# Late attention steps: transposes of x, products and transposes of queries of three neighbouring steps in one place

### What does this kernel compute?

```python
# q, k, v: (4, 8, 576, 64); d_model 512, d_ff 1536, 2304 tokens
kv = np.einsum('bhsd,bhse->bhde', k, v)
out = np.einsum('bhsd,bhde->bhse', q, kv)
rms = np.sqrt(np.mean(out * out, axis=-1, keepdims=True) + 1e-06)
attn = out / rms * g_norm
x = attn.transpose(0, 2, 1, 3).reshape(2304, 512)

x = (x @ w_a) * (x @ w_b) @ w_out            # first layer
return (sigmoid(x @ w_gate) * (x @ w_val)) @ w_out2   # second layer
```

### Which lines change?

One table, `LATE_AT`, gives the places 4, 10, 14, 18, 21, 25, 29, 32, 36, 40, 43, 47, 51 and 55. At each, TensorE transposes `x` of step `s - 1`, then does the products of step `s`, then transposes the queries of step `s + 1` (the first place has no transposes of x, the last two no queries, the last one no products). Before, the queries of a step stood one product ahead of its `attend`, and its `transpose_x` four to six products behind (mostly four), sometimes at the same place as another step's piece. The jobs of keys times values of the last batch stand together at place 15 and no longer at 13 and 14. ScalarE's order at a place becomes root, write_x, square, copy_q. Nothing that is computed changes.

```diff
--- before.py
+++ after.py
@@ -86,10 +86,12 @@
     PRODUCTS_FIRST = ((0, 0), (1, 0), (0, 3), (0, 2), (0, 1), (0, 4), (0, 6), (0, 5))
 
 
-    KV_LATE_AT = {1: (2, 0), 2: (2, 1), 13: (3, 0), 14: (3, 1)}
-    QUERY_AT = {4 + 15 * n // 4 + 2 * (n == 3): LATE + n for n in range(ALL_STEPS - LATE)}
-    ATTEND_AT = {k + 1: s for k, s in QUERY_AT.items()}
-    X_AT = {k + (6 if k == 11 else 5): s for k, s in QUERY_AT.items()}
+    KV_LATE_AT = {(2, 0): 1, (2, 1): 2, (3, 0): 15, (3, 1): 15}
+
+    LATE_AT = (4, 10, 14) + tuple(18 + 37 * n // 10 for n in range(11))
+    QUERY_AT = {k: LATE + n + 1 for n, k in enumerate(LATE_AT[:-2])}
+    ATTEND_AT = {k: LATE + n for n, k in enumerate(LATE_AT[:-1])}
+    X_AT = {k: LATE + n for n, k in enumerate(LATE_AT[1:])}
 
     OUT_FROM = 8
     X_AT_FIRST = min(X_AT.values())
@@ -200,7 +202,10 @@
 
         def late_batch(k):
 
-            return max((b for at, (b, group) in KV_LATE_AT.items() if group == HEAD_GROUPS - 1 and at <= k), default=0)
+            return max((b for (b, group), at in KV_LATE_AT.items() if group == HEAD_GROUPS - 1 and at <= k), default=0)
+
+        def kv_copied_at(k):
+            return [b for (b, group), at in KV_LATE_AT.items() if group == HEAD_GROUPS - 1 and at == k - 1]
 
         def before_in_bank(place, s):
             return max((i for i in range(s) if place(i) == place(s)), default=-1)
@@ -906,7 +911,7 @@
                     pe.wait_ge(kv_loaded[2 * group + c], 32 * (b + 1))
                 if b >= EARLY_BATCHES:
 
-                    at = [k for k, job in KV_LATE_AT.items() if job == (b, group)][0]
+                    at = KV_LATE_AT[b, group]
                     pe.wait_ge(qT_ready, max([LATE] + [s + 1 for k, s in QUERY_AT.items() if k < at]))
                     pe.wait_ge(x_ready, max([X_AT_FIRST] + [s + 1 for k, s in X_AT.items() if k < at]))
                 elif b or group:
@@ -965,18 +970,19 @@
             def late(v, i):
 
                 k = 7 * v + i
-                if k in KV_LATE_AT:
-                    keys_times_values(*KV_LATE_AT[k])
+                if k in X_AT:
+                    if late_batch(k):
+                        pe.wait_ge(kv_odd_ready, kv_copies(late_batch(k), HEAD_GROUPS - 1))
+                    transpose_x(X_AT[k])
+                if k in ATTEND_AT:
+                    attend(ATTEND_AT[k])
                 if k in QUERY_AT:
                     if late_batch(k):
                         pe.wait_ge(kv_even_ready, kv_copies(late_batch(k), HEAD_GROUPS - 1))
                     transpose_q(QUERY_AT[k])
-                if k in ATTEND_AT:
-                    attend(ATTEND_AT[k])
-                if k in X_AT:
-                    if late_batch(k):
-                        pe.wait_ge(kv_odd_ready, kv_copies(late_batch(k), HEAD_GROUPS - 1))
-                    transpose_x(X_AT[k])
+                for job, at in KV_LATE_AT.items():
+                    if at == k:
+                        keys_times_values(*job)
 
             def product(tau, v, i):
                 u = unit(tau, v)
@@ -1164,6 +1170,7 @@
             transpose_q(7)
             product(0, 0, 4)
             attend(7)
+            transpose_q(8)
             product(0, 0, 6)
             product(0, 0, 5)
             for tau in range(ALL_TILES):
@@ -1231,16 +1238,16 @@
 
             def late(v, i):
                 k = 7 * v + i
-                if KV_LATE_AT.get(k - 1, (0, 0))[1]:
-                    copy_kv(KV_LATE_AT[k - 1][0], BOTH)
+                for b in kv_copied_at(k):
+                    copy_kv(b, BOTH)
+                if k - 1 in ATTEND_AT:
+                    root(ATTEND_AT[k - 1])
+                if k in X_AT:
+                    write_x(X_AT[k])
+                if k in ATTEND_AT:
+                    square(ATTEND_AT[k])
                 if k in QUERY_AT:
                     copy_q(QUERY_AT[k])
-                if k - 1 in ATTEND_AT:
-                    root(ATTEND_AT[k - 1])
-                if k in ATTEND_AT:
-                    square(ATTEND_AT[k])
-                if k in X_AT:
-                    write_x(X_AT[k])
 
             def split_w(u, g):
                 if u >= ALL_UNITS:
@@ -1456,6 +1463,7 @@
             keep_c11(0, 0)
             split_w(1, 3)
             square(7)
+            copy_q(8)
             root(7)
 
             for tau in range(ALL_TILES):
@@ -1813,6 +1821,7 @@
             split_w(1, 3)
             invert(7)
             sum_c12(0, 0)
+            normalise(7)
             copy_kv(2, BOTH)
 
             for tau in range(ALL_TILES):
```

### What does the profiler show before the change?

One profiled execution on the slowest core, in us unless ns is written; L12 is line 12 of the kernel. 1 busy time (PEld: TensorE's weight loads), 2 busy tenths in 40 slices (PEclk: granted clock), 3 DMA queues, 4 the chain that ended last, 5 costly groups with the idle time before them and its releaser, 6 DMA issues.

```text
span 871.2 us, 16810 instructions
## 1 busy us (share of the span) xinstructions
PE 858.0 (98%) x6007; PEld 839.9 (96%) x6007; DVE 667.2 (77%) x1310; ACT 522.9 (60%) x1062; POOL 19.4 (2%) x69
## 2 busy tenths in 40 slices
PE   7999999999999999999999999999999999999998
PEld 4799999999999999999999999999999999999998
DVE  4987788864888895989996888895677885676673
ACT  5866665554666575666575565574666565656453
POOL 1111110000000000000000000000000000000000
PEclk9999999999999999999999999999999999999999
DMA  9782258895678892799982345785446586445276
GB/s 340 255 301 83 90 174 326 316 322 191 227 248 302 270 307 74 254 313 328 355 276 98 134 159 196 236 289 145 145 146 218 195 290 168 145 146 212 79 241 196
DMA packets 96519, 191.43 MB, mean 220 GB/s; under 512 B 6836, under 2 KB 47028, under 8 KB 96436
## 3 DMA queue, kind: packets, MB, share of 16 engines
q1 hardware_dynamic: 96356, 190.28, 64.5%
q10 hardware_dynamic: 80, 0.07, 0.0%
HBM read 147.85 MB, written 42.47 MB: 218 GB/s over the span
## 4 chain that ended last, share of the span: by engine, by line
PE 93%; DMA 3%; DVE 2%; SPq 1%; issue 1%; ACT 0%; POOLq 0%; POOL 0%; DVEq 0%; ACTq 0%
PE psum L1023 57%; PE psum L1113 16%; PE psum L1111 10%; PE psum L1059 5%; PE psum L943 2%; PE psum L961 1%; PE psum L900 1%; PE psum L920 1%; DMA q_in<-in_q_dram 1%; DMA wo_raw<-in_moe_w_out_dram 1%; DMA wo<-wo_dram 1%; SPq L619 0%; DVE w_lo L1651 0%; DVE t_raw L1680 0%; DVE normed L1568 0%
## 5 line engine op out<-in xcount | busy, mean ns | idle before, releaser
L1023 PE MATMUL psum<-x_hi,w_hi 128*128 128x384 f32 x1008 | 341.2, 339 | 1.1 <-DVE x L1591 0.6
L1023 PE MATMUL psum<-x_hi,w_lo 128*128 128x384 f32 x1008 | 337.8, 335 | 0.0
L1023 PE MATMUL psum<-x_lo,w_hi 128*128 128x384 f32 x1008 | 337.2, 335 | 0.0
L1023 PEld LDWEIGHTS psum<-x_hi,w_hi 128*128 128x128 f32 x1008 | 189.2, 188 | 5.1 <-issue 2.8
L1023 PEld LDWEIGHTS psum<-x_lo,w_hi 128*128 128x128 f32 x1008 | 189.4, 188 | 0.0
L1023 PEld LDWEIGHTS psum<-x_hi,w_lo 128*128 128x128 f32 x1008 | 189.2, 188 | 0.0
L1361 ACT ACTIVATE h_parts<-h 128x384 fp32r<-128x384 f32 x188 | 96.7, 522 | 77.0 <-PE psum L1113 37.4
L1651 DVE TENSOR_TENSOR w_lo<-s_raw,w_hi 128x512 fp32r<-128x512 f32 x144 | 98.6, 686 | 52.4 <-ACT w_hi L1256 52.3
L1113 PE MATMUL psum<-wo,h_parts 128*128 128x256 f32 x1134 | 136.5, 283 | 0.0
L1113 PEld LDWEIGHTS psum<-wo,h_parts 128*128 128x128 f32 x1134 | 136.4, 192 | 0.0
L1651 DVE TENSOR_TENSOR w_lo<-w_raw,w_hi 128x512 fp32r<-128x512 f32 (+1 forms) x144 | 79.3, 551 | 65.1 <-ACT w_hi L1256 65.0
(11 more groups left out here) (101 smaller groups left out, 799.7 us busy)
## 6 DMA issues: line engine op xcount, KB each, us to landing
wo<-wo_sums_dram SPq DMA_DIRECT2D x60, 512.0 KB, 4.4
wo<-wo_dram SPq DMA_DIRECT2D x57, 512.0 KB, 5.3
s_raw<-s_dram SPq DMA_DIRECT2D x48, 512.0 KB, 4.9
s_dram<-s_raw SPq DMA_DIRECT2D x24, 512.0 KB, 3.8
wo_dram<-wo SPq DMA_DIRECT2D x24, 512.0 KB, 7.3
w_raw<-in_moe_w_a_dram SPq DMA_DIRECT2D x18, 512.0 KB, 3.5
w_raw<-in_moe_w_b_dram SPq DMA_DIRECT2D x18, 512.0 KB, 4.1
wo_sums_dram<-wo SPq DMA_DIRECT2D x9, 1024.0 KB, 8.2
```

The source lines that it names most:

```text
L1023: last = pe.matmul(to[:, 0:HT], w[:, u % 2, at, c, :], xx[:, i, c, :], start=(OPENS[i] and c == 0 and n_pass == 0), stop=(c == 1 and n_pas ...
```

### What were the times without the change?

| | before |
|---|---|
| time, median of 3 runs | 873.98 us (872.79 to 874.11) |
| span of the profiled execution | 871.2 us |
| TensorE matmul busy | 858.0 us (98%) |
| VectorE busy | 667.2 us (77%) |
| ScalarE busy | 522.9 us (60%) |
| GpSimd busy | 19.4 us (2%) |
| granted TensorE clock, 40 slices | 9 tenths or more in each |
| TensorE in the chain that ended last | 93% of the span |

### Faster or slower?

New time over old: 1.006, so slower.

| | before | changed |
|---|---|---|
| time, median | 874.05 us (4 runs, 872.79 to 874.93) | 880.74 us (4 runs, 878.37 to 882.22) |
| ratio to before | | 1.006, 95% interval 1.0038 to 1.0082 |
| span of the profiled execution | 871.2 us | 876.6 us |

The changed kernel is slower by 0.4 to 0.8%, that is 3.3 to 7.2 us. The page of the changed kernel has the same work at the same length; the granted clock is 9 tenths or more in every slice.

A forecast was written before the change was run, and what follows sets the result against it. TensorE was taken to bound the kernel where the change acts; 873.98 us less 0.7 us saved on switches plus 2.3 us lost to waits gave about 875.6 us, range 873.0 to 877.6 us.

The forecast's parts named there:

- no difference beyond 0.2%: Whole kernel: the time stays within 0.2% of the kernel before, chance 0.46; faster had 0.12, slower 0.42.
- TensorE bounds the kernel there: Where the change acts TensorE is busy for 67.77 of 68.00 us, so a pause goes straight into the end.
- The chain from a step's products to its normalised result: Late steps: products ended at 66.43 us, normed at 70.80 us, 4.4 us later.
- TensorE comes back after 4.7 us: TensorE reaches the transposes of x after the query transposes and products between: four make 4.7 us, three make 3.6 us.
- The three places with three products between: Gaps 18 to 21, 29 to 32 and 40 to 43: pauses of 0.8, 0.9 and 0.1 us expected.
- The six gaps of four products with a full step: Full gaps of four products have no slack left and lose 0.5 us in all.
- all pauses together: Waits of TensorE ahead of the transposes of x: 2.3 us lost in sum.
- Merging blocks: Some 24 stand-alone blocks merge on TensorE, each saving an estimated 0.1 us of edge, 2.4 us.
- the dearer place of the transposes of x: At about a dozen places these transposes move ahead of attention products, 0.18 us more each, roughly 2.1 us.
- the keys and values together: Keys times values done in one block save another 0.2 us.
- one wait gone: TensorE's wait of 0.23 us for copied queries goes.
- The strongest way to a slower kernel: Chain beyond 4.9 us wherever VectorE's own sums lie between; most gaps pause 0.3 to 1 us: 877.5 us; slower had 0.42.

### Why was the prediction wrong?

It forecast 875.6 us, no difference beyond 0.2% as the likeliest case and 873.0 to 877.6 us as the range. Measured were 880.74 us against 874.05 us, ratio 1.006 (1.0038 to 1.0082).

The main cause of the slowdown: in the new order TensorE asks for the normalised result of a step (`normed`) at the head of the next step's block (the pieces that stand together at one place), before VectorE has written it, and since it works in order the layer's products behind it wait too. The late stretch below is the time on TensorE from the end of step 7's products to the first layer matmul behind product 55 and all late blocks. In the trace the transposes of x start 0.10 to 0.11 us behind the end of `normed` at each large pause, and the pauses sum to 5.2 us. With the transposes of x alone moved one product later, the kernel took 874.83 us against 874.68 us of the kernel before (ratio 1.0001, 0.999 to 1.0013) and the late stretch shrank by 5.2 us, from 83.7 to 78.5; with them moved to the end of the same block it took 874.40 us against 874.53 us (ratio 0.9997, 0.9982 to 1.0012).

Point by point:

- *TensorE bounds the kernel there, so a pause goes straight into the end.* Right. With 46 more transposes put into that stretch of the kernel before, its late stretch grew by 5.0 us and its time by 5.6 us (3.7 to 7.5).
- *The chain from a step's products to its normalised result takes 4.4 us, TensorE comes back after 4.7 us (four products between) or 3.6 us (three).* The mechanism was right: a pause is what the chain takes longer than the return. The returns were right too (4.67 and 3.63 us in the rows); the 4.4 us were not, as the next point shows. The three places with three products between lost 2.5 us against the 1.8 forecast: 0.78, 1.12 and 0.62 us against 0.8, 0.9 and 0.1.
- *The six gaps of four products with a full step lose 0.5 us in all, and all pauses together 2.3 us.* This is the step that failed. These six lost 2.6 us, of which 1.07 and 0.93 us at two places, and all pauses together 5.2 us. One figure of the chain, 4.4 us, was taken from one step and used for all. In the kernel before, the chains of its ten full late steps already took 4.4 to 5.5 us, 4.8 in the mean, and the 4.4 us was the shortest of them. The longest runs from 98.84 to 104.35 us:

```profile
98.84 0.44 PE L1023 MATMUL psum<-x_hi,w_hi 128*128 128x384 f32 x1
...
103.66 0.69 DVE L1568 TENSOR_TENSOR normed<-psum,inv_rms 128x512 f32<-128x512 f32 x1
```

  The same subtraction (chain and 0.1 us, less 4.67 or 3.63 us) with each step's own chain of the kernel before gives an estimate of 5.5 us of pauses in all, near the 5.2 us measured, though with 4.3 us of it at the gaps of three. The spread differs because the chains moved: in the changed kernel they took 3.5 to 5.6 us, 4.6 in the mean, so they did not grow on the whole. The kernel before did not wait, because TensorE came back later there, with four or five products and other pieces between: 0.3 us or more behind the end of `normed` at every late step. Between the pieces of the chain VectorE works the layer's list in order, and moving the places changed what stands there. At the place with 0.93 us four sums of the output weights had stood behind `normalise` before, and the step's chain was 4.9 us; now they stand between `invert` and `normalise`, take 1.53 us, and the chain is 5.5 us:

```profile
112.08 0.20 DVE L1561 RECIPROCAL inv<-rms 128x8 f32<-128x8 f32 x1 [0.39 <-ACT rms L1217]
112.20 1.53 DVE L1688 TENSOR_TENSOR x<-x 128x256 f32<-128x256 f32 x4
113.65 0.69 DVE L1659 TENSOR_TENSOR w_lo<-s_raw,w_hi 128x512 fp32r<-128x512 f32 x1
114.25 0.16 DVE L1566 SCALAR_TENSOR_TENSOR inv_rms<-correction,inv 128x8 f32<-128x8 f32 x1
114.45 0.69 DVE L1576 TENSOR_TENSOR normed<-psum,inv_rms 128x512 f32<-128x512 f32 x1
```

  The same rows of the kernel before, where those sums (there L1680) come last:

```profile
107.98 0.19 DVE L1553 RECIPROCAL inv<-rms 128x8 f32<-128x8 f32 x1
108.09 0.64 DVE L1651 TENSOR_TENSOR w_lo<-w_raw,w_hi 128x512 fp32r<-128x512 f32 x1
109.11 0.17 DVE L1558 SCALAR_TENSOR_TENSOR inv_rms<-correction,inv 128x8 f32<-128x8 f32 x1 [0.37 <-POOL correction L876]
109.31 0.69 DVE L1568 TENSOR_TENSOR normed<-psum,inv_rms 128x512 f32<-128x512 f32 x1
109.92 1.55 DVE L1680 TENSOR_TENSOR x<-x 128x256 f32<-128x256 f32 x4
```

  At the place with 1.07 us it was the sums and gated products of a unit. `sum_sq` ended at 52.53 us; three of VectorE's operations for the layer stood between it and `invert`, and three more ahead of `normalise`, which ended at 56.70:

```profile
51.84 0.69 DVE L1553 TENSOR_REDUCE sum_sq<-squares 128x8 f32<-128x512 f32 x1 [0.39 <-ACT squares L1212]
...
54.09 0.19 DVE L1561 RECIPROCAL inv<-rms 128x8 f32<-128x8 f32 x1
...
55.82 0.16 DVE L1566 SCALAR_TENSOR_TENSOR inv_rms<-correction,inv 128x8 f32<-128x8 f32 x1
```

  With `normalise` alone set right behind `invert` in VectorE's list, these two pauses fell to 0.15 us and none, though idling for GpSimd gave part back (late stretch 82.6 us, ratio 1.0054, 1.0034 to 1.0074). At the gap of three where 0.1 us was forecast and 0.62 measured, the chain was 4.15 us: shorter than 4.4, but not the 3.7 us that 0.1 us would need.
- *Merging blocks saves 2.4 us of edges, the dearer place of the transposes of x takes back 2.1 us, and with the keys and values together and one wait gone 0.7 us are saved.* The net was about right: what is left of the late stretch when its pauses ahead of x are taken off is 78.5 us, against 79.6 us before, 1.1 us less. In it are two waits of the kernel before that went (0.3 and 0.6 us) and one of 0.4 us that came ahead of the first block. The second of them, 0.6 us of a layer matmul for `h`, was not in the forecast. What is left for merging itself is some 0.6 us, 0.3 of them with the keys and values; the terms of 2.4 and 2.1 us were not measured one by one. The extra cost charged for transposes of x ahead of attention products, 0.18 us, is there in the rows of the late blocks as 0.15 us (0.56 against 0.41 us), but it is no net cost, since the same edge then is not paid between layer matmuls and products. The Trainium skill, "TensorEngine Tiling (Array Packing)", section "Key Properties", says that changing the tiling mode drains TensorE. The attention products use 128x64 tiles and the transposes and layer matmuls around them 128x128, and rows agree with it: 0.27 us and not 0.17 us from a layer matmul's start to the products' start. The order inside a block does not change how often the tile shape changes.
- *The strongest way to a slower kernel was a chain longer than 4.9 us wherever VectorE's own sums lie between, with pauses at most gaps and 877.5 us.* That is nearest to what happened: at the place with 0.93 us, from 109.64 us to 115.14 us, the chain took 5.5 us, and seven of the twelve places paused for 0.2 us or more. But only two chains in the changed kernel that TensorE waited for were longer than 4.9 us, and the way was priced too low, below the lower end of the launches measured (878.37 us).

The ratio makes the slowdown 5.2 us (3.3 to 7.2); the late stretch has 4.1 us of it. The rest, up to 3 us by the interval, is not settled, but the traces show nothing of it beyond scatter: what lies behind the late stretch took 749.5 us in the changed kernel, and 747.5 and 749.9 us in two profiles of the kernel before (counted there with the one product more that stands ahead of it). A wait of 1.1 to 1.7 us for a transfer in a later tile is no sign of the change, as it stands in a profile of the kernel before too (1.33 us). The first output work shows waits of 0.42 and 0.27 us where the kernel before has one of 0.21, which would be 0.5 us.

### What carries over to other kernels?

When a consumer is moved in the list of an engine that bounds the kernel, take the distance to its producer at every place, and build the chain anew there from the lists of the engines it passes through: what stands between its pieces in the new order sets its length, not the length seen at one place before. If one length is to be used at first, read it at every place and take the long ones: here the chains of full steps ran from 4.4 to 5.5 us in the kernel before, against returns of 3.6 and 4.7 us. In a merged block put the piece that waits for another engine last: here that alone, with the same blocks, gave back all that the change had lost. Before a difference of 1 to 2 us between two single profiles is explained, look whether a second profile of the same kernel shows it.

### What did the runs show of the hardware?

- A block of 4 transposes, 16 products of 128x64 tiles and 4 transposes cost the same with four of the transposes moved from its head to its end: 2.16 and 2.14 us from the layer matmul ahead of it to the one behind it, though one boundary alone looks 0.15 us dearer (0.56 against 0.41 us).
- Four 128x128 transposes done twice took 0.43 us more of TensorE and not four times the 0.087 us at which transposes follow each other within a group. Four transposes of queries followed by those of x, to another bank, took 0.44 us as well; what the 0.08 us between two groups is was not tried.
- An identical kernel showed in one profile a wait of 1.33 us for a 512 KB transfer that its other profile does not have; its times ran from 872.67 to 877.62 us.
